# Linear attention and two dense mixers on one core: the last two levels of the first batch as products of two chunks, w loaded first, a new program list

## The diff under test

For s < 3, levels 16 and 32 are no longer 32 matmuls of one chunk (48x64 by 48x32) but 16 matmuls of two neighbouring chunks (48x128 by 48x64), of which ScalarE copies only the blocks on the diagonal, in 8 copies for level 16 and 4 for level 32 in place of 4 and 2. The first w is loaded ahead of the first r and k, all joins of the first decays stand ahead of the first carry, and that carry is two operations, one for r and one for k, each with its own semaphore; both wait for the plain copies that ScalarE takes (`plain_done`). The list `ORDER` is rearranged throughout (only its head is shown).

```diff
@@ -35,6 +35,7 @@
 QS = SU // CH
 PH = PAIRS * QS
 LEVELS = (1, 2, 4, 8, 16, 32)
+JOINS = LEVELS[1:] + (CH,)
 RING, ACC = 0, 2
 PAIR_BANK = (4, 6, 2)
 
@@ -56,43 +57,43 @@
 
 
 ORDER = """
-    r:2 F:0 W:0 L2:0 F:1 L1:0 k:2 L4:0 W:1 c:0 L8:0 c:1 d:2 v:0 L2:1 w:0 L1:1 r:3 L4:1 F:2 W:2 i:0 c:2 L16:0 c:3 c:4
-    L2:2 L8:1 c:5 L32:0 L4:2 v:1 w:1 k:3 L16:1 L8:2 T:0 w:2 d:3 L32:1 w:3 L16:2 D:0 c:6 T:1 L1:2 R:0 c:7 w:4 w:5
-    L32:2 D:1 R:1 c:8 F:3 v:2 A:0 B:0 Z:0 c:9 T:2 w:6 A:1 w:7 w:8 B:1 q:0 r:4 Z:1 D:2 R:2 L1:3 v:3 P:0 c:10 W:3 w:9
-    k:4 A:2 B:2 Z:2 L2:3 P:1 L4:3 G1.0.0.0 G1.0.0.1 P:2 c:11 c:13 L8:3 U.0.0.0 L16:3 C1.0.0.0 c:12 c:14 c:15 w:10
-    w:11 C1.0.0.1 w:12 L32:3 w:13 c:16 c:17 w:14 w:15 F:4 C1.0.0.2 C2.0.0.0 C2.0.0.1 W:4 T:3 w:16 C1.0.0.3 L2:4 D:3
-    C1.0.0.4 c:18 C2.0.0.2 L4:4 L1:4 C1.0.0.5 w:17 w:18 C2.0.0.3 C2.0.0.4 L8:4 c:19 C2.0.0.5 X.0.0.0 U.0.1.0 w:19
-    tap.0.0.0 tap.0.0.1 L16:4 A:3 C1.0.1.0 C1.0.1.1 tap.0.0.2 tap.0.0.3 B:3 Z:3 gate.0.0.0 C2.0.1.0 V.0.0.0 M.0.0.0
-    tap.0.0.4 L32:4 gate.0.0.1 C1.0.1.2 M.0.0.1 C2.0.1.1 T:4 S.0.0.0 F:5 S.0.0.1 W:5 O.0.0.0 C2.0.1.2 D:4 L2:5
...
+    r:2 F:0 W:0 L2:0 F:1 L1:0 c:0 k:2 r:3 L4:0 F:2 W:1 L8:0 c:1 L2:1 v:0 d:2 w:0 L4:1 c:2 c:3 W:2 L16:0 c:4 L1:1
+    L2:2 c:5 L8:1 i:0 L32:0 L4:2 k:3 L16:1 L8:2 d:3 w:1 T:0 L32:1 w:2 w:3 L16:2 v:1 D:0 L1:2 R:0 T:1 c:6 L32:2 c:7
+    D:1 R:1 F:3 w:4 c:8 c:9 v:2 w:5 A:0 B:0 Z:0 w:6 T:2 w:7 w:8 A:1 B:1 Z:1 r:4 D:2 R:2 c:10 W:3 L1:3 k:4 A:2 w:9
+    P:0 B:2 Z:2 q:0 v:3 L2:3 P:1 L4:3 G1.0.0.0 P:2 G1.0.0.1 L8:3 c:11 c:13 U.0.0.0 L16:3 c:12 c:14 w:10 C1.0.0.0
+    w:11 C1.0.0.1 c:15 w:12 L32:3 c:16 w:13 w:14 w:15 C1.0.0.2 C2.0.0.0 T:3 F:4 C2.0.0.1 W:4 c:17 C1.0.0.3 D:3 L2:4
+    C1.0.0.4 C2.0.0.2 w:16 L4:4 w:17 C2.0.0.3 C1.0.0.5 c:18 w:18 L1:4 c:19 L8:4 C2.0.0.4 C2.0.0.5 X.0.0.0 U.0.1.0
+    w:19 L16:4 tap.0.0.0 tap.0.0.1 A:3 C1.0.1.0 B:3 tap.0.0.2 L32:4 tap.0.0.3 C1.0.1.1 gate.0.0.0 Z:3 C2.0.1.0
+    tap.0.0.4 gate.0.0.1 V.0.0.0 M.0.0.0 M.0.0.1 S.0.0.0 S.0.0.1 C2.0.1.1 C1.0.1.2 F:5 W:5 T:4 O.0.0.0 C2.0.1.2 D:4
...
 
 
 
-BY_SCALAR = {"L16": 4, "L32": 2}
+BY_SCALAR = {"L16": 8, "L32": 4}
 
 
 def copies(s, name):
@@ -322,6 +323,7 @@
                 return w_sides[home(s)][0:RD, :]
             return wp_sides[home(s)][0:RD, W_AT[m]:W_AT[m] + PH * CH // m]
 
+        first_r_in = sem("first_r_in")
         rk_in = [sem(f"rk_in{i}") for i in range(4)]
         decay_in = [sem(f"decay_in{i}") for i in range(3)]
         v_in = [sem(f"v_in{i}") for i in range(2)]
@@ -380,6 +382,14 @@
                 return PAIRS * (QS * s + q)
             return STATES * (s // SUPERS - 1) + QS * (s % SUPERS) + q + PAIRS * STATES
 
+        def loaded(s):
+
+            return 32 * landings(s) - (16 if landing(s) == landing(0) else 0)
+
+        def carried(s, m):
+
+            return next_done[m], s + (2 if m == 1 else 1)
+
         def chunks_of(s):
 
             return QS - 1 if s % SUPERS == SUPERS - 1 else QS
@@ -411,12 +421,13 @@
                     sp.wait_ge(ds_done, 4 * (before + 1))
                 for side in sides:
                     cols = slice(side * PH * CH, (side + 1) * PH * CH)
-                    sp.dma_start(rk_sides[at][0:RD, cols], rk[b, i][:, cols]).then_inc(rk_in[at], 16)
+                    sp.dma_start(rk_sides[at][0:RD, cols], rk[b, i][:, cols])\
+                        .then_inc(first_r_in if (s, side) == (0, 0) else rk_in[at], 16)
 
             def load_w(s):
 
                 b, i = divmod(s, SUPERS)
-                need(sp, next_done[1], tenant(s))
+                need(sp, next_done[1], tenant(s) and tenant(s) + 1)
                 need(sp, decay_done[2], tenant(s))
                 sp.dma_start(w_sides[home(s)][0:RD, :], w[b, i]).then_inc(decay_in[home(s)], 16)
 
@@ -459,8 +470,8 @@
                 elif name == "q":
                     sp.dma_start(cw[:, :, :].rearrange("p d t -> p (d t)"), conv_d).then_inc(cw_in, 16)
 
+            load_w(0)
             load_rk(0)
-            load_w(0)
             sp.dma_start(own_masks[:, :], mask_d).then_inc(mask_in, 16)
             load_rk(1)
             load_w(1)
@@ -519,7 +530,9 @@
 
             def first_operands(s):
 
-                act.wait_ge(rk_in[landing(s)], 32 * landings(s))
+                if s == 0:
+                    act.wait_ge(first_r_in, 16)
+                act.wait_ge(rk_in[landing(s)], loaded(s))
                 need(act, lev_done[1], 4 * tenant(s))
                 steps = [[PH * CH - 1, 2], [2, PH * CH // 2]]
                 plain, first = rk_sides[landing(s)][0:RD, 1:2], first_rk[home(s)][0:RD, 1:2]
@@ -546,13 +559,17 @@
                     bank, m = bank_of(s, name), int(name[1:])
                     act.wait_ge(lev_done[m], 4 * (s + 1))
                     act.wait_ge(into_done[landing(s)], INTO[(s, name)])
-                    a = at_sides[landing(s)].rearrange("p (w h) t -> p w h t", w=2)
-                    products = ps[:, bank:bank + 2, 0:PH // 2 * CH // 2].rearrange("p w (h t) -> p w h t", t=CH // 2)
+                    a = at_sides[landing(s)].rearrange("p (w h c) t -> p w h c t", w=2, c=2)
                     for side in range(2):
-                        for n in range(CH // (2 * m)):
-                            rows = slice(side * CH + 2 * m * n, side * CH + 2 * m * n + m)
-                            copy(a[rows, :, :, 2 * m * n + m:2 * m * (n + 1)], products[rows, :, :, m * n:m * (n + 1)])\
-                                .then_inc(into_done[landing(s)], 1)
+                        for c in range(2):
+                            for at0 in range(0, CH, 2 * m):
+                                to, of = slice(side * CH + at0, side * CH + at0 + m), slice(c * CH + at0, c * CH + at0 + m)
+                                col = (c * CH + at0) // 2
+                                one = ps[of, bank + slot(side, 0), col:col + 1]
+                                other = ps[of, bank + slot(side, 2), QS * CH + col:QS * CH + col + 1]
+                                copy(a[to, :, :, c, at0 + m:at0 + 2 * m],
+                                     bass.AP(one.tensor, one.offset, [list(one.ap[0])] +
+                                             [[other.offset - one.offset, 2], [CH, QS], [1, m]]))                                    .then_inc(into_done[landing(s)], 1)
                 elif name == "T":
                     bank = bank_of(s, name)
                     act.wait_ge(kt_done, s + 1)
@@ -679,6 +696,21 @@
                 two = decays(s, m // 2).rearrange("p (n two) -> p n two", two=2)
                 mul(decays(s, m), two[:, :, 0], two[:, :, 1]).then_inc(decay_done[m], 1)
 
+            def first_joins_and_carry():
+
+                dve.wait_ge(decay_in[home(0)], 16)
+                for m in JOINS:
+                    join_decays(0, m)
+                steps = [[2, PH * CH // 2], [1, 1]]
+                second, first = r_sides[landing(0)][0:RD, 1:2], k_sides[landing(0)][0:RD, 0:1]
+                for n, (side, semaphore) in enumerate(((second, first_r_in), (first, rk_in[landing(0)]))):
+                    part = bass.AP(side.tensor, side.offset, [list(side.ap[0])] + steps)
+                    decay = decays(0, 1).rearrange("p (n two) -> p two n", two=2)[:, n].unsqueeze(2)
+                    dve.wait_ge(semaphore, 16)
+                    if n == 0:
+                        dve.wait_ge(plain_done, 1)
+                    mul(part, part, decay).then_inc(next_done[1], 1)
+
             def carry(s, m):
 
                 blocks = PH * CH // (2 * m)
@@ -688,7 +720,7 @@
                 decay = decays(s, m).rearrange("p (n two) -> p two n", two=2).unsqueeze(3)\
                     .to_broadcast([RD, 2, blocks, m])
                 if m == 1:
-                    dve.wait_ge(rk_in[landing(s)], 32 * landings(s))
+                    dve.wait_ge(rk_in[landing(s)], loaded(s))
                     dve.wait_ge(plain_done, s + 1)
                     dve.wait_ge(decay_in[home(s)], 16 * max(s - 1, 1))
                 else:
@@ -742,15 +774,18 @@
                 if name == "R":
                     first_states(s)
                 elif name == "W":
-                    carry(s, 1)
-                    join_decays(s, 2)
-                    join_decays(s, 4)
+                    if s == 0:
+                        first_joins_and_carry()
+                    else:
+                        carry(s, 1)
+                        join_decays(s, 2)
+                        join_decays(s, 4)
                 elif name == "L1":
                     into_a(s, "L1")
                 elif name[0] == "L":
                     m = int(name[1:])
                     carry(s, m)
-                    if 4 * m <= CH:
+                    if 4 * m <= CH and s:
                         join_decays(s, 4 * m)
                     if s >= SUPERS or name not in BY_SCALAR:
                         into_a(s, name)
@@ -898,6 +933,19 @@
                             if at0 == PH // 2 - 1:
                                 ins.then_inc(done, 1)
 
```

(57 more changed lines are left out.)

## What the kernel has to compute

```python
for t in range(S):                              # S = 768, D = 48, 8 heads, 4 batches
    cur = einsum('bhd,bhe->bhde', u[None] * k_t, v_t)
    y[:, :, t] = einsum('bhd,bhde->bhe', r_t, state + cur)
    state = w_t[:, :, :, None] * state + einsum('bhd,bhe->bhde', k_t, v_t)
x = y as [B, S, 384]
xt = x.transpose(0, 2, 1)
h = maximum(xt @ w_tok1, 0) @ w_tok2            # 768x256, 256x768
u = x + h.transpose(0, 2, 1)
x = u + maximum(u @ w_ch1, 0) @ w_ch2           # 384x1536, 1536x384
gate = sigmoid(causal convolution of x with 5 taps, per channel)
out = (gate * (x @ w_val)) @ w_out              # 384x384 each
```

## The kernel as it stood

| what | value |
|---|---|
| median of 3 runs | 617.61 us (615.33 to 618.57) |
| the profiled execution | 616.01 us, span 614.2 us |
| PE (TensorE matmul) busy | 588.3 us, 96% of the span |
| DVE (VectorE) busy | 397.7 us, 65% |
| ACT (ScalarE) busy | 217.9 us, 35% |

### Its profile

The page is one execution under the profiler, slowest core; times in us unless marked ns, Lnnn a source line. Parts: engine busy times, 40 slices in busy tenths (PEclk is TensorE's granted clock), DMA queues, the critical chain, the costliest instruction groups (busy, mean ns, idle before and its releaser), DMA issues.

```text
span 614.2 us, 22746 instructions
## 1 busy us (share of the span) xinstructions
PE 588.3 (96%) x10444; PEld 573.5 (93%) x10444; DVE 397.7 (65%) x672; ACT 217.9 (35%) x407; POOL 39.4 (6%) x67
## 2 busy tenths in 40 slices
PE   3778999999999999999999999999999999999997
PEld 3768989999999999999999999999999999999997
DVE  6977998695675684485666683576774281362266
ACT  4329526245224341234226142323333241131233
POOL 0000001102100200200300200300300200000000
PEclk9999999999999999999999999999999999999999
DMA  8633563022031121003104020103000000000001
GB/s 245 204 113 112 147 197 105 15 89 58 2 88 58 30 61 58 2 3 94 52 15 127 8 87 28 33 3 88 2 30 27 2 1 27 2 1 1 27 2 51
DMA packets 14864, 35.19 MB, mean 57 GB/s; under 512 B 1776, under 2 KB 8176, under 8 KB 14768
## 3 DMA queue, kind: packets, MB, share of 16 engines
q1 hardware_dynamic: 11184, 29.01, 16.3%
q10 hardware_dynamic: 3584, 4.72, 2.2%
HBM read 29.01 MB, written 4.72 MB: 55 GB/s over the span
## 4 chain that ended last, share of the span: by engine, by line
PE 89%; DVE 6%; issue 3%; ACT 1%; DMA 1%; SPq 0%; DVEq 0%; ACTq 0%
PE ps L873 89%; DVE rk L664 1%; DMA w<-in_w_dram 1%; DVE at L721 1%; DVE gate_last L836 1%; DVE st L738 1%; DVE rk_next L664 1%; ACT rk L513 0%; DVE ch L670 0%; DVE wp L664 0%; DVE at_next L721 0%; DVE xs L761 0%; ACT fk L513 0%; DVE x_last L779 0%; ACT ch L513 0%
## 5 line engine op out<-in xcount | busy, mean ns | idle before, releaser
L873 PE MATMUL ps<-hid,ch 128*128 128x256 f32 x1296 | 163.2, 282 | 0.0
L873 PEld LDWEIGHTS ps<-hid,ch 128*128 128x128 f32 x1296 | 156.6, 188 | 0.7
L873 PE MATMUL ps<-us,ch 128*128 128x256 f32 x1188 | 149.4, 282 | 0.5 <-ACT us L513 0.5
L873 PEld LDWEIGHTS ps<-us,ch 128*128 128x128 f32 x1188 | 142.8, 188 | 1.8 <-DVE us L795 0.7
L773 DVE SCALAR_TENSOR_TENSOR hid<-ps,hid 128x512 fp32r<-128x512 f32 x72 | 49.6, 690 | 128.5 <-ACT hid L608 128.5
L608 ACT ACTIVATE hid<-ps 128x512 fp32r<-128x512 f32 x72 | 43.0, 599 | 181.3 <-PE ps L873 181.1
L873 PE MATMUL ps<-rk 48*64 48x32 f32 (+1 forms) x2240 | 47.8, 243 | 17.8 <-DVE rk L664 12.5
L873 PEld LDWEIGHTS ps<-rk 48*64 48x64 f32 (+1 forms) x2240 | 44.2, 162 | 21.6 <-issue 19.6
L836 DVE SCALAR_TENSOR_TENSOR gate<-xf,cw,gate 128x256 f32<-128x256 f32 x132 | 57.1, 480 | 2.2 <-ACT gate L587 1.2
L664 DVE TENSOR_TENSOR rk<-rk,wp 112x1024 f32<-112x1024 f32 x35 | 43.0, 1228 | 7.4 <-PE ps L873 7.4
L664 DVE TENSOR_TENSOR rk_next<-rk_next,wp 112x1024 f32<-112x1024 f32 x25 | 30.5, 1219 | 13.9 <-PE ps L873 13.9
(11 more groups left out here) (94 smaller groups left out, 642.9 us busy)
## 6 DMA issues: line engine op xcount, KB each, us to landing
rk<-in_rk_dram SPq DMA_DIRECT2D x14, 448.0 KB, 5.0
w<-in_w_dram SPq DMA_DIRECT2D x12, 448.0 KB, 3.9
vs<-in_v_dram SPq DMA_DIRECT2D x12, 384.0 KB, 6.1
raw_ch<-in_moe_w_ch_dram SPq DMA_DIRECT2D x12, 384.0 KB, 3.9
rk_next<-in_rk_dram SPq DMA_DIRECT2D x10, 448.0 KB, 5.4
out_dram<-gate ACTq DMA_DIRECT2D x22, 192.0 KB, 1.9
...
```

Source lines behind the costliest of these rows:

```text
L873: return nc.tensor.matmul(out, lhsT, rhs, start=start, stop=stop, skip_group_check=True, **kw)
```

## Measured

The edit cost 1.5% of the run time.

The changed kernel takes 625.25 us (624.46 to 627.15, 6 runs) where the kernel before took 616.47 us (613.68 to 618.62, 6 runs): a ratio of 1.0146, 95% interval 1.0115 to 1.0176. It is 1.5% slower; 0.6% faster had been forecast. The profiled execution has a span of 623.0 us where that of before had 614.2.

The account below looks back on a forecast made before the run. TensorE was taken to bound the kernel, though in the first 60 us it mostly waits for VectorE's carries. Terms 0.35 - 2.7 + 0.2 - 1.5 = -3.6 us gave 614.0 us, range 610.0 to 618.5.

Parts of the forecast that it names:

- largest term: Levels 16 and 32 as wide products: 4.1 us saved over six levels, two thirds of it counted, -2.7 us.
- the price of a wide product: Levels 16 and 32: half as many instructions at an estimated 40 ns, 1.3 us a level and not 2.0 us.
- The strongest rival: Wider weights load in twice the time, later first carry and copies delay weight splits: 620.9 us; slower had chance 0.14.
- The start: First carry ends near 10.4 us and not 9.2, +1.2 us; joins give back about 0.85; sum +0.35 us.
- The new list: Fills some of the 10 us in which TensorE idles between 10 and 60 us: -1.5 us.
- The copies: ScalarE's copies: about 1.1 us more for each super unit, mostly in idle time, +0.2 us.

## Afterwards

### Why the prediction was wrong

The prediction was 614.0 us, 0.6% faster, with 610.0 to 618.5 as its range; the kernel takes 625.25 us, where the one before took 616.47 us beside it. It placed the effects rightly (all before 97 us), and it is right that before the change TensorE waits there mostly for VectorE's carries (12.5 of 17.8 us of idle time ahead of the products of r and k). But its largest term had the wrong sign, and with the wide products the wait turned round: from 30 to 60 us TensorE is now busy all the time.

**The main cause: products with weights 128 wide.** The step that failed is the price of a wide product. The prediction took half as many instructions at an estimated 40 ns for the wider weights, so 1.3 us for a level in place of 2.0 us, and 4.1 us saved over six levels. A wide level took 3.6 to 3.7 us at the lower of TensorE's two clocks and 2.0 us at the upper one; on average an instruction took 105 ns, and the six levels kept TensorE busy for 20.1 us where levels 16 and 32 had taken 9.0 us. With this part alone in the kernel before, it took 623.44 us, 7.1 us more than the 616.36 us measured beside it. With it alone taken out of the changed kernel, that took 621.65 us, 3.6 us less.

Two runs show what in it costs. With half the moving columns the instruction still took 104 ns, so it isn't the useless products off the diagonal. With each wide product cut into two of 64 columns of weights, which write to the two halves of the partitions, twice as many instructions took 31 ns each, and the kernel took 622.08 us with the same copies, 0.4 us from the kernel with products of one chunk. The start times say why. Products of 64 columns start four at a time (two sets of rows, two halves of the output), and at the lower clock a round of four takes 107 ns. Products of 128 columns start two at a time (the two sets of rows), and a round takes 213 ns. Half the instructions, half as many side by side: the number of rounds in a level stays, and each round takes twice as long.

The Trainium skill, "TensorE: Matmul & The Clock Gate", section "LDWEIGHTS (loading the stationary operand)", says that the load goes with the number of columns, whatever the rows are, at columns over 1.2 GHz, 107 ns for 128. The traces agree on what it goes with (53, 107 and 213 ns a round for 32, 64 and 128 columns at the lower clock, and no change with the moving columns), but a round of these float32 products takes twice the page's figure at the lower clock and 112 ns for 128 columns at the upper one; there the measurement decides. "TensorEngine Tiling (Array Packing)", section "Key Properties", of the same skill says that different tiles can load weights and multiply in parallel, and the starts in fours and in twos agree.

**A second error in the same term.** The old levels were taken at 2.0 us each, but level 32 had weights only 32 wide and took 1.08 us. Even at 40 ns an instruction the six levels would have saved about 1.3 us (9.0 less 7.7) and not 4.1.

**The strongest rival had half of the mechanism.** It was that wider weights load in twice the time, so that nothing is saved, 620.9 us. That is what a round does. It left out that half as many run side by side, so an instruction took more than three times the old 31 ns. No float32 product of 48 rows with weights wider than 64 stood in the trace of before, but one row there came near, the transposition of k, with float32 weights of 112 rows and 128 columns:

```profile
43.70 1.75 PE L873 MATMUL ps<-ident,rk 112*128 112x112 f32 x8
```

That is 218 ns for each instruction, one at a time. Two side by side at this pace are 109 ns each, near what was measured.

**The start was sized at +1.2 us and is +3.7 us.** The prediction had the first carry end near 10.4 us, since r and k land last. The first product begins at 13.02 us. r and k were there at 9.08 and not 7.9 us, and ScalarE's table load of 1.28 us came behind its wait for them, where it had been over at 2.5 us. A tiny copy ahead of that wait put the load back to 1.19 us and the first product to 10.96 us. What this is worth at the end is small: the start alone made the kernel before 1.9 us slower, and taking it out of the changed kernel gave 0.5 us.

**The new list was to give 1.5 us and gave nothing.** Alone it took 617.83 us, 1.5 us more than before. It ran ahead until 69 us and then left TensorE waiting 3.59 us for VectorE's states. Moving the first token products into that gap left it at 617.24 us.

**The copies were right.** They were put at 1.1 us more for each super unit, mostly in idle time; 1.11 us was measured, and the kernel with cut products bears them at no visible cost.

**What isn't settled.** The parts don't add: 7.1, 1.9 and 1.5 us alone make 10.5, and together they cost 8.8. Start and list without the products cost 5.3 us. TensorE's clock rises at another place in each of these kernels, near 69 us before and near 58 us after the change. Useless products that kept it up from 70 to 80 us left the changed kernel at 625.13 us. In the kernel with the new start and list alone they only moved the gap: the median stayed at 622.38 us, though four of ten executions took 616.7 to 618.5 us. So the clock isn't shown to be the cause of the 5.3 us, nor ruled out, and no other was found.
